# A recurrence and two dense layers on one core: input loads in head order, transposes in halves, fewer output transfers

### Which function is being tuned?

```python
for t in range(S):
    y[:, :, t] = einsum('bhd,bhde->bhe', r_t, state)
    Sa = einsum('bhde,bhe->bhd', state, a_t)
    state_decay = state * w_t[:, :, None, :] - einsum('bhd,bhe->bhde', Sa, b_t)
    state = state_decay + einsum('bhd,bhe->bhde', v_t, k_t)
x = y.transpose(0, 2, 1, 3).reshape(B * S, H * D)
h = x @ w_in                                    # 3072 x 2048
g = where(h >= 1, h, where(h <= -1, 0, (h + 1) ** 2 / 4))
x = g @ w_out
out = maximum(maximum(x @ w1, x @ w2), x @ w3) @ w_out2
```

### What was edited?

Eight things are done together. (1) r and v are loaded in head order, one transfer a batch row, where two were used, one for the even and one for the odd heads; vz changes its layout to match. (2) r and v (with z) are transposed head by head, by plain products with the 64x64 unit matrix. (3) The transposes of w, a, b, of the denominators and of the state are done in halves of 64 partitions, each half to a bank of its own. (4) PSUM is held as four tensors of two banks. (5) y goes out in two transfers a group, not four; xT has the tokens in chunks of 64 over the four batch rows, and load_x uses eight transfers a block, not four. (6) k is loaded by the sync queue. (7) The product for k moves from GpSimd to VectorE, the copies bk from VectorE to ScalarE. (8) The order tables are other ones.

```diff
 def load_x(sp, x, xT, n, loaded):
     for k, rows, parts in ((0, slice(0, P), slice(0, P)), (1, slice(P, 2 * P), slice(0, P)),
                            (2, slice(2 * P, DM), slice(0, W)), (2, slice(2 * P, DM), slice(W, P))):
-        src = xT[rows, :].rearrange("d (b s) -> d b s", b=B)[:, :, bass.ds(n * C, C)]
-        sp.dma_start(x[parts, k, :].rearrange("p (b t) -> p b t", b=B), src).then_inc(loaded, 16)
+        for half in range(C // CH):
+            src = xT[rows, bass.ds(n * TOK + half * (B * CH), B * CH)]
+            dst = x[parts, k, :].rearrange("p (b c t) -> p b c t", b=B, t=CH)[:, :, half, :]
+            sp.dma_start(dst, src.rearrange("d (b t) -> d b t", b=B)).then_inc(loaded, 16)
...
-        pair = [ctx.enter_context(nc.psum_tensor(f"pair{i}", [P, 2, 512], F32)) for i in range(3)]
-        single = [ctx.enter_context(nc.psum_tensor(f"single{i}", [P, 1, 512], F32)) for i in range(2)]
+        pair = [ctx.enter_context(nc.psum_tensor(f"pair{i}", [P, 2, 512], F32)) for i in range(4)]
...
         ORDER = {
-            "PE": [("g", 0), ("p", 0), ("gs", 0), ("qt", 0), ("a", 9), ("w", 11), ("z", 0), ("dn", 10), ("ys", 0),
-                   ("k", 1), ("vz", 0), ("yt", 0), ("n", 9), ("st", -1), ("rr", 0), ("r", 2), ("b", 10), ("ak", 1),
-                   ("xy", 0)],
-            "ACT": [("load a0", 9), ("load w0", 11), ("rates", 2), ("load k0", 2), ("load b1", 10), ("r", 1),
-                    ("b", 9), ("p", 0), ("gs", 0), ("load b0", 10), ("qt", 0), ("load k1", 3), ("z", 0), ("w", 11),
-                    ("k", 1), ("vz", 0), ("load w1", 12), ("st", -1), ("dense", 0), ("inverse", 0), ("load a1", 10)],
-            "DVE": [("ak", 0), ("inverse", 0), ("x", -1), ("y", -1), ("scan", 10), ("a", 9), ("dense", 0), ("bk", 0),
-                    ("dn", 10), ("n", 9), ("bn", 10), ("rr", 0)],
-            "POOL": [("kn", 1), ("step", 0), ("step", 0), ("step", 0), ("stTc", -1), ("step", 0), ("total", -1),
-                     ("step", 0), ("step", 0), ("step", 0), ("step", 0), ("step", 0)],
-            "SP": [("load v1", 1), ("load v0", 1), ("system", 8), ("load r0", 2), ("solved", 1), ("load r1", 2),
-                   ("dense", -1), ("unit", 8), ("y", -1), ("inverse", 1)],
+            "PE": [("g", 0), ("p", 0), ("gs", 0), ("qt", 0), ("a", 9), ("w", 11), ("z", 0), ("dn", 10), ("k", 1),
+                   ("ys", 0), ("vz", 0), ("yt", 0), ("n", 9), ("st", -1), ("rr", 0), ("r", 2), ("ak", 1), ("xy", 0),
+                   ("b", 10)],
+            "ACT": [("r", 1), ("load a0", 10), ("rates", 1), ("load b1", 10), ("b", 9), ("p", 0), ("gs", 0),
+                    ("qt", 0), ("w", 11), ("z", 0), ("k", 1), ("vz", 0), ("load b0", 11), ("st", -1), ("dense", 0),
+                    ("bk", 1), ("inverse", 0), ("load w0", 13), ("load w1", 12), ("load a1", 10)],
+            "DVE": [("ak", 0), ("inverse", 0), ("x", -1), ("y", -1), ("kn", 1), ("scan", 10), ("a", 9), ("dn", 10),
+                    ("n", 9), ("dense", 0), ("rr", 0), ("bn", 10)],
+            "POOL": [("step", 0), ("step", 0), ("step", 0), ("stTc", -1), ("step", 0), ("total", -2), ("step", 0),
+                     ("step", 0), ("step", 0), ("step", 0), ("step", 0)],
+            "SP": [("dense", -1), ("system", 8), ("load r0", 2), ("load v0", 1), ("load k0", 2), ("load v1", 2),
+                   ("solved", 1), ("unit", 8), ("load k1", 2), ("y", -1), ("inverse", 1), ("load r1", 3)],
...
         START = {
-            "PE": [("w", 3), ("n", 6), ("k", 17), ("r", 16), ("ak", 17), ("b", 5), ("dn", 4), ("a", 4)],
-            "ACT": [("load k1", 13), ("load b1", 4), ("load a1", 3), ("load w0", 1), ("load a0", 3), ("load k0", 5),
-                    ("load b0", 3), ("b", 5), ("w", 2), ("load w1", 0), ("k", 15)],
-            "DVE": [("n", 3), ("scan", 0), ("a", 2), ("step", 0), ("dn", 1), ("step", 0), ("bn", 1)],
+            "PE": [("k", 15), ("w", 3), ("n", 6), ("dn", 4), ("b", 5), ("ak", 18), ("r", 14), ("a", 4)],
+            "ACT": [("k", 17), ("load w0", 1), ("load a1", 3), ("load b1", 4), ("load a0", 3), ("w", 2), ("b", 5),
+                    ("load b0", 3), ("load w1", 1)],
...
-        SOLVE_FROM, SOLVE_AT = [3, 3, 5, 5, 5, 5, 8], 8
+        SOLVE_FROM, SOLVE_AT = [3, 4, 5, 5, 5, 7, 7], 14
         OPENS = {"gs": "g", "xy": "ys"}
         MORE = {"yt": "ys"}
         READERS = {"xy": ("x", "y")}
-        BANK = {"g": 2, "p": 3, "qt": 3, "a": 1, "w": 4, "z": 0, "dn": 3, "ys": 1, "k": 2, "vz": 0, "n": 2, "st": 4,
-                "rr": 0, "r": 3, "b": 4, "ak": 2}
-        bank_of = {n: (pair + single)[at] for n, at in BANK.items()}
+        BANK = {"g": 2, "p": 3, "qt": 3, "a": 1, "w": 2, "z": 0, "dn": 3, "ys": 1, "k": 2, "vz": 0, "n": 2, "st": 3,
+                "rr": 0, "r": 3, "b": 0, "ak": 2, "fp": 1, "qf": 3}
+        bank_of = {n: pair[at] for n, at in BANK.items()}
...
-                if n in ("r", "v"):
-                    for s in range(2):
-                        eng.dma_start(by_parity(n, g, j)[:, s], src.rearrange("(p s) t e -> s t p e", s=2)[s])\
-                            .then_inc(loaded[n][g % NATS[n]], 16)
-                else:
-                    eng.dma_start(natural(n, g)[rows(j)], src.rearrange("h t e -> t h e"))\
-                        .then_inc(loaded[n][g % NATS[n]], 16)
+                into = vz[g % NATS["v"]][:, 0, j, :, 0:D] if n == "v" else natural(n, g)
+                eng.dma_start(into[rows(j)], src.rearrange("h t e -> t h e"))\
+                    .then_inc(loaded[n][g % NATS[n]], 16)
 
             return stage
 
         def loads_of(n, g):
-            return (64 if n in ("r", "v") else 32) * (g // NATS[n] + 1)
+            return 32 * (g // NATS[n] + 1)
...
-                for j in range(2):
-                    n0 = (2 * (g % 2) + j) * S + g // 2 * CH
-                    for s in range(2):
-                        dst = xT.rearrange("(p s e) n -> s e p n", s=2, e=D)[s, :, :, n0:n0 + CH]
-                        sp.dma_start(dst, yT[rows(s, D), j, :, :]).then_inc(y_stored, 16)
+                n0 = g // 2 * (B * CH) + g % 2 * (2 * CH)
+                for s in range(2):
+                    dst = xT.rearrange("(p s e) n -> s e p n", s=2, e=D)[s, :, :, n0:n0 + 2 * CH]
+                    sp.dma_start(dst, yT[rows(s, D), :, :, :].rearrange("e p j t -> e p (j t)")).then_inc(y_stored, 16)
...
             def transposed(n, g, x):
                 ps = begin(n, g)
                 for p in range(HP):
-                    last = nc.tensor.transpose(ps[:, 0, p * P:(p + 1) * P], x[:, p, :, :].rearrange("t s e -> t (s e)"),
-                                               ident[:, :])
+                    for j in range(2):
+                        last = nc.tensor.transpose(ps[:, j, p * CH:(p + 1) * CH],
+                                                   x[rows(j), p, :, :].rearrange("t s e -> t (s e)"),
+                                                   ident[rows(j), rows(j)])
                 last.then_inc(done[n], 1)
+
+            def turned(to, x, half):
+                return nc.tensor.matmul(to, x, ident[rows(half), rows(half)], start=True, stop=True)
+
+            def r_(g):
+                need(loaded["r"][g % NATS["r"]], loads_of("r", g))
+                if g == 0:
+                    need(cleared, CLEARED)
+                ps = begin("r", g)
+                for m in range(HP):
+                    s, q = divmod(m, 2)
+                    for j in range(2):
+                        for i in range(2):
+                            last = turned(ps[rows(i), j, m * CH:(m + 1) * CH],
+                                          padded_nat["r"][g % NATS["r"]][rows(j), 2 * q + i, s, :], j)
+                last.then_inc(done["r"], 1)
...
-                        src = vz[g % NATS["v"]][:, 0, j, s, 2 * q:2 * q + 2, :]
-                        last = nc.tensor.transpose(ps[:, j, m * P:(m + 1) * P], src.rearrange("t i e -> t (i e)"),
-                                                   ident[:, :])
+                        at = (j * HP + m) * CH
+                        for half in range(2):
+                            for i in range(2):
+                                h = 2 * (2 * q + i) + s
+                                last = turned(ps[rows(i), half, at:at + CH], vz[g % NATS["v"]][rows(half), 0, j, h, :],
+                                              half)
...
             def dn(g):
...
                 ps = begin("dn", g)
                 for p in range(HP):
                     at = (2 * p + 1) * (CH + 1) - CH + 1
-                    nc.tensor.transpose(ps[:, 0, p * P:(p + 1) * P], rates[g % RATED][:, at:at + P], ident[:, :])
-                    last = nc.tensor.transpose(ps[rows(0), 0, p * P:(p + 1) * P], decay(g)[:, p, 0, 1:CH + 1],
-                                               ident[:, :])
+                    for s in range(2):
+                        nc.tensor.transpose(ps[:, s, p * CH:(p + 1) * CH], rates[g % RATED][rows(s), at:at + P],
```

(92 more changed lines are left out.)

32 lines of the change are left out of this document (16 added, 16 removed), and 16 rows, old and new, of the table FINISH.

### What does the profiler show before the change?

The page is one execution under the profiler, slowest core; times in us unless marked ns, Lnnn a source line. Parts: engine busy times, 40 slices in busy tenths (PEclk is TensorE's granted clock), DMA queues, the critical chain, the costliest instruction groups (busy, mean ns, idle before and its releaser), DMA issues.

```text
span 1034.5 us, 29780 instructions
## 1 busy us (share of the span) xinstructions
PE 953.1 (92%) x12330; PEld 803.8 (78%) x12330; DVE 512.3 (50%) x705; ACT 390.0 (38%) x719; POOL 450.6 (44%) x629
## 2 busy tenths in 40 slices
PE   5647999999988888998999999999999999999998
PEld 4536878888876677776888888888888888888887
DVE  7896776677643542895243324332433243234321
ACT  2114555555554554563233323331333133324321
POOL 4585595959587960332133123321332233123311
PEclk9886999999998999999999999999999999999999
DMA  6764667675645541561000100010001000100000
GB/s 103 117 115 69 137 104 146 104 142 100 135 85 114 113 83 29 170 182 39 1 27 1 31 1 26 0 30 0 25 0 30 0 25 0 30 0 26 1 0 26
DMA packets 242915, 61.27 MB, mean 59 GB/s; under 512 B 223728, under 2 KB 238832, under 8 KB 242800
## 3 DMA queue, kind: packets, MB, share of 16 engines
q1 hardware_dynamic: 147760, 44.86, 19.5%
q10 hardware_dynamic: 95040, 14.76, 8.8%
HBM read 44.89 MB, written 14.68 MB: 58 GB/s over the span
## 4 chain that ended last, share of the span: by engine, by line
PE 60%; SPq 17%; DVE 6%; issue 6%; POOL 4%; DMA 3%; ACT 2%; ACTq 2%; DVEq 0%; POOLq 0%
PE ring L1225 22%; PE acc L1225 17%; PE ring L1235 8%; SPq L266 8%; PE acc L1291 4%; PE ring L1267 3%; SPq L349 3%; SPq L304 2%; SPq L363 2%; POOL sysX L455 2%; ACTq L269 2%; POOL prod L451 1%; PE single L488 1%; PE pair L685 1%; DVE xsum L934 1%
## 5 line engine op out<-in xcount | busy, mean ns | idle before, releaser
L1413 POOL TENSOR_TENSOR hid_lo<-sq,hid_hi 128x512 fp32r<-128x512 f32 x132 | 173.9, 1318 | 444.3 <-ACT hid_hi L1352 444.3
L451 POOL TENSOR_TENSOR prod<-sysX 128x220 f32<-128x220 f32 (+14 forms) x191 | 98.2, 514 | 70.2 <-DMA sysX<-systems 51.1
L1464 DVE TENSOR_SCALAR clip<-ring 128x512 f32<-128x512 f32 x96 | 66.1, 689 | 116.8 <-PE ring L1235 113.9
L455 POOL TENSOR_TENSOR sysX<-sysX,prod 128x220 f32<-128x220 f32 (+14 forms) x191 | 111.9, 586 | 15.0
L1352 ACT CAST hid_hi<-sq 128x512 fp32r<-128x512 f32 x132 | 82.0, 621 | 95.4 <-DVE sq L1470 73.6
L1376 ACT ACTIVATE sq<-clip 128x512 f32<-128x512 f32 x96 | 60.7, 632 | 131.5 <-DVE clip L1464 129.7
L1470 DVE SCALAR_TENSOR_TENSOR sq<-clip,sq 128x512 f32<-128x512 f32 x96 | 70.7, 736 | 60.1 <-ACT sq L1376 60.1
L1495 DVE TENSOR_TENSOR sq<-ring,clip 128x512 f32<-128x512 f32 x36 | 24.9, 692 | 120.3 <-PE ring L1235 98.0
L1225 PE MATMUL acc<-hid_hi,wout_hi 128*128 128x512 f32 x192 | 75.9, 395 | 4.8 <-POOL hid_lo L1413 4.5
L1398 ACT COPY clip<-ring 128x512 f32<-128x512 f32 x36 | 21.2, 589 | 153.6 <-PE ring L1235 153.6
L1225 PE MATMUL ring<-x_hi,win_hi 128*128 128x512 f32 x192 | 75.0, 390 | 0.8 <-DVE settled L1567 0.8
(11 more groups left out here) (167 smaller groups left out, 2162.1 us busy)
## 6 DMA issues: line engine op xcount, KB each, us to landing
nat_r<-in_r_dram SPq DMA_DIRECT2D x96, 40.0 KB, 2.9
nat_k<-in_k_dram ACTq DMA_DIRECT2D x48, 80.0 KB, 3.1
vz<-in_v_dram SPq DMA_DIRECT2D x96, 40.0 KB
xT<-yT SPq DMA_DIRECT2D x96, 40.0 KB
out_dram<-res SPq DMA_DIRECT2D x24, 160.0 KB, 1.8
inverses_T<-sysX SPq DMA_DIRECT2D x7, 512.0 KB, 4.2
nat_w<-in_w_dram ACTq DMA_DIRECT2D x44, 80.0 KB
nat_a<-in_a_dram ACTq DMA_DIRECT2D x44, 80.0 KB, 3.3
```

Of the source, the lines that this page charges most:

```text
L451: g_.tensor_tensor(some, X[:, 0:j, j:j + 1].to_broadcast([P, j, rest]), X[:, j:j + 1, j + 1:BLK].to_broadcast([P, j, rest]), ALU.mult)\
L455: g_.tensor_tensor(X[:, 0:j, j + 1:BLK], X[:, 0:j, j + 1:BLK], some, ALU.add)\
L1413: nc.gpsimd.tensor_tensor(hid[at % HB][1][:, :], sq[at % 2][:, :], f32(hid[at % HB][0][:, :]), ALU.subtract)\
L1464: nc.vector.tensor_scalar(clip[f % 2][:, :], ring[(f + 2) % 4][:, :], -1.0, None, ALU.max).then_inc(clipped, 1)
```

### How long did it take before?

| | us |
|---|---|
| time, median of 3 | 1039.23 |
| lowest, highest | 1031.49, 1040.92 |
| span of the profiled execution, first to last instruction (no separate time of it is given) | 1034.5 |
| TensorE (PE) busy | 953.1 (92%) |
| TensorE weight load (PEld) busy | 803.8 (78%) |
| VectorE (DVE) busy | 512.3 (50%) |
| ScalarE (ACT) busy | 390.0 (38%) |
| GpSimd (POOL) busy | 450.6 (44%) |

### Did it help?

Slower: a run takes 3.6% more time than it did.

The kernel after takes 1075.7 us (median of 4 runs, 1068.14 to 1076.67), the kernel before 1039.5 us beside it: the ratio is 1.036, 95% interval 1.031 to 1.041. It is 36 us slower, where 18 us faster was forecast.

What follows compares the result with a forecast made beforehand. It took the sync queue and TensorE, both nearly without a gap in the recurrent stage, as the bounds; about 10 us less TensorE work plus 8 to 10 us less idle time made 18 us, giving 1021 us, range 1003 to 1039.

Steps and rivals of the forecast that it cites:

- The queue stops being a limit and TensorE is left: Recurrent stage, sync queue: fewer loads and stores take off about 16% of its time, 2.2 us a group, leaving TensorE.
- the sum: TensorE, per group: halves -0.8 and about -0.2 us, v and z products +0.4, r +0.1; net -0.5 us.
- The prediction's own rival: TensorE: 44 more products at full issue slots, VectorE's longer product and new order; +0.6 us a group, 1053 us; slower 0.13.
- TensorE's work shrinks by 0.5 us a group, 10 us in all: Recurrent stage, TensorE: halves save more than plain products add; net -0.5 us a group, about -10 us over 20 steady groups.
- A third to a half of TensorE's 22.7 us of idle time would go with the queue: TensorE from 200 to 400 us: 8 to 10 us of its idle time goes once the sync queue stops limiting.
- The halves of w, a, b, the denominators and the state save 1.0 us a group: TensorE's transposes: halves give -0.8 us a group for w, a, b and the state, about -0.2 for the denominators.
- The second stage stays: The second stage, 600 us, was to stay as it is, though each block loads x in eight pieces.

### Why was the prediction wrong?

The main cause: TensorE waits for its own instructions, which come to it in 16 KB pieces of 256. In twenty steady groups (a group is 64 time steps of two batch rows) the kernel after takes 38.4 us more than before, and TensorE's idle time at the ends of those pieces rises by 44.5 us, from 6.6 to 51.1. Its busy time is nearly the same, 250.1 for 251.9 us. The plain products that transpose r, v and z head by head take two matmul records and two weight loads each, where a transpose takes one of each; with the halves, a full group grew from 396 to 504 records, 792 to 1008 instructions. At 62 a us 1008 instructions take 16.3 us, and the first twelve groups, all of them full, had a period of 16.2 us (14.1 before) with TensorE busy for 12.9 of it. Over all twenty the period went from 13.8 us to 15.7.

Three runs show that it is this:

- With the products replaced by transposes of head pairs in halves, and two loads a batch row for r and v, the kernel took 1049.3 us; with k's loads moved to ScalarE's queue besides, 1037.2, which is the time of before (1.001, 0.999 to 1.003). The order, the moved operations, the halves and the stores of the change were all still in it.
- The kernel before with nothing changed but products for v and z took 1048.7 us (1.011, 1.008 to 1.014): 56 records a group more, 2 us more busy time in twenty groups and 11.5 us more idle time at piece ends.
- The kernel after with the old order and the old division of work took 1081.2 us (1.043, 1.040 to 1.046), so those are not the cause.

Where the steps of the prediction stand:

- *"The queue stops being a limit and TensorE is left": the first half right.* The sync queue went from 4 to 89 us of waits in 290, and left the chain. But TensorE was left with a limit that the sum did not have. The sum priced the products by the busy time of their like (v and z +0.4 us a group, r +0.1) and never by their number. In busy time they cost no more than that: 1.44 us a group for 1.18 for v and z, 0.76 for 0.66 for r. The price that was missing is the pace of the supply: the products have 72 records, 144 instructions, a group more than transposes in halves, by an estimate 2.3 us at 62 a us, and the halves add 72 instructions more. This is the step that failed. The prediction's own rival had it in sight, with 44 more products (there are 48 in place of 12 transposes) that "cost full issue slots", and priced it with two other things at 0.6 us a group; measured were 1.9.
- *TensorE's work shrinks by 0.5 us a group, 10 us in all: right for full groups alone.* In the first twelve TensorE is busy 12.9 us a group for 13.4. In the other eight it is busy 12.0 for 11.4, so that 1.8 us are left of the 10. The clock granted to it fell over the steady part from 0.98 to 0.93, from 300 to 400 us to 0.89, and the same products lasted longer: those of the last step of a group 288 ns each for 276. That the clock made all of the difference isn't shown.
- *A third to a half of TensorE's 22.7 us of idle time would go with the queue: wrong.* In twenty groups its idle time rose from 24.6 to 64.8 us. A queue that never rests looked like a limit, since the chain of waits ran through it. With two stores for four, alone, the queue gained 18 us of waits and the kernel nothing (0.998, 0.995 to 1.001). It was full, but its transfers came in time. It was near its edge all the same: in two kernels with the new order, no products and as many issues a group as before TensorE waited 16 us for the inverses that the queue carries, and with two issues a group taken off it they were 12 and 16 us faster. A resource may be full and not on the path, and the test for it is to give it slack.
- *The halves of w, a, b, the denominators and the state save 1.0 us a group: right.* Those lines are busy 2.6 us a full group for 3.6, in the kernel after too. In the four experiments with halves and no products TensorE was busy 230.7 to 242.6 us in twenty groups, 9 to 21 us less than before. None of it reached the end. Some went to waits for PSUM pairs that now are shared (13.5 us for b's alone), some to the 36 records, 72 instructions, a group that halves add (idle at piece ends 11.6 to 24.6 us).
- *The second stage stays: right.* From the last group to the end it is 623.7 us for 621.1.

The kernel before was closer to this limit than its rows showed: it ran at 55.4 instructions a us, and 12 stops in mid-operation of 9.1 us in all were there to be seen, under "issue".

### What carries over to other kernels?

Count an engine's instructions as well as its busy time. Here TensorE could be given about 62 instructions a us, weight loads counted; small products of float32 (two records and two loads each) come near that, and a transpose that is one record is a bad trade for products that last as long but are four or eight times the instructions. Idle time marked "issue" in the middle of an operation, at a fixed step of 256 instructions, is the sign of it. And a queue that issues without a pause is not shown to be the limit by that: look for the wait that ends last at its consumers.

### What did the runs show of the hardware?

The supply of code, in numbers. TensorE's code comes in packets of 16,384 bytes, one every 4.58 us on average in the kernel before and every 4.15 us in the kernel after (100 to 400 us); the packet itself takes 1.08 us in both.

Fetching does not run ahead of the work in the kernel after: at all 73 piece ends in that stretch TensorE passed the place (instruction 193 or 194) on average 1.48 us after the last packet had landed, never under 1.13, and the next packet started only after it had passed, on average 1.58 us later. Together that is 4.14 us, the distance of the packets, and 256 instructions in it are 62 a us. Why a packet starts so long after TensorE has passed the place, and why TensorE goes on so long after it has landed, stays open.

Three kernels with different order and different numbers of stops ran at 61.6, 61.8 and 62.0 instructions a us. With the data loads cut to an eighth the pace was 65.7 and the mean distance of packets 3.89 us; what shrank is the time until the next packet starts, from 1.58 to 1.29 us. All 45 stops of the kernel after and all 12 of the kernel before lie at the same place of their piece, instruction 193 or 194 of 256.

The Trainium skill, "Advanced Engine Details and Errata", section "ISA Cache", has a line of 16 KB holding 256 instructions, and the traces agree (258 by the count above). The Trainium skill, "Runtime: NRT & Kernel Launch", section "Instruction fetch mechanics", says that crossing a 16 KB boundary costs one DMA tail-bump, "mostly hidden". Here 51.1 us of 314.9 were not hidden, so the measurement decides against it for a TensorE stream of small matmuls.

A transfer of 80 KB with 512 runs took the sync queue 0.60 to 0.64 us to issue at the median, the same as one of 40 KB with 256 in the kernel before (0.62), which is why loading r and v in one transfer each was worth while to the queue. The lines are of the kernel after, then of the kernel before (min/median/max ns):

```profile
L261 SPq DMA_DIRECT2D nat_r<-in_r_dram x26: 601/602/1396, 201.4 to 392.0; - x26
L261 SPq DMA_DIRECT2D nat_k<-in_k_dram x26: 601/636/1953, 209.4 to 399.1; - x26
```

```profile
L266 SPq DMA_DIRECT2D vz<-in_v_dram x57: 595/617/1417, 199.8 to 383.2; - x57
```
